# Low halves of the weights shared by two engines, and the first levels of a batch moved by a slot

### What is the reference?

```python
# B, H, S, D = 4, 8, 768, 48; DM = H*D = 384
for t in range(S):                                   # attention
    state = sigmoid(f_logit)[:, :, t, :, None] * state + k[:, :, t] (x) v[:, :, t]
    y[:, :, t] = q[:, :, t] @ state
x = y as (B, S, DM)
u = x + (x^T @ U @ V)^T                              # U (768, 32), V (32, 768)
x2 = u + relu(u @ w_ch1) @ w_ch2                     # w_ch1 (384, 1536), w_ch2 (1536, 384)
h = relu(x2 @ w_in)                                  # w_in (384, 1024)
c = conv over tokens, 3 taps per channel, of h
out = (h * sigmoid(c)) @ w_out                       # w_out (1024, 384)
```

### What was edited?

The pieces with an odd number from 7 on get their low half from VectorE, counted by a semaphore of their own (`w_lo_more`); whoever waited for the count of low halves now waits for both counts. In the first batch VectorE does level 0 of the next batch's first duo after the three `u_lo` of `mix`, where it did it before them; the other engines keep their place. The other steps of that batch's threaded attention come one slot later. In the later batches level 0 of the first duo moves from slot 1 to slot 0, and level 1 stays in slot 2. The own product of the batch after next comes behind the rounding (`split2`) of its slot. The low half of vstack is made by VectorE in step T of the last duo of batch 0, where it was made in that of the first. GpSimd's gating of k_t at level 0 has no axis of length one left.

```diff
+def on_vector(i):
+    return i >= 2 * FIRST and i % 2 == 1
+
+def low_halves(n, vector):
+    return sum(on_vector(i) == vector for i in range(n))
...
-            order += [("piece", FIRST + i) for i in range(3)] + [("mix", 0, i) for i in range(CT)]
+            order += [("piece", FIRST + i) for i in range(3)] + [("mix", 0, i) for i in range(CT)] + [("level0", DUOS)]
...
-                    s = (len(STEPS) + 1) * j + i + (st == Y and j < DUOS - 1) - (st == EVEN)
-                    if b == 0:
-                        s -= 2
-                    if s < 0:
+                    if j == 0 and (st == EVEN or (b, st) == (0, 0)):
                         continue
+                    s = (len(STEPS) + 1) * j + i + (st == Y and j < DUOS - 1) - (st == EVEN or (j, st) == (0, 0)) - (b == 0)
...
-            if b + 2 < B:
-                at.setdefault(2 * N1 + 2 * N2 - 2, []).append((n + DUOS, EVEN))
...
+            if s == 2 * N1 + 2 * N2 - 2 and b + 2 < B:
+                order.append(("att", DUOS * (b + 2), EVEN))
...
+        def weights_split(engine, n):
+            engine.wait_ge(w_lo_done, low_halves(n, False))
+            if low_halves(n, True):
+                engine.wait_ge(w_lo_more, low_halves(n, True))
...
                 if i >= STAGES:
-                    sp.wait_ge(w_lo_done, i - STAGES + 1)
+                    was = i - STAGES
+                    sp.wait_ge(w_lo_more if on_vector(was) else w_lo_done, low_halves(was + 1, on_vector(was)))
...
-                    if n < DUOS:
+                    if 0 < n < DUOS:
                         act.wait_ge(vstack_ready, 1)
-                    else:
+                    elif n >= DUOS:
...
-                elif st == T and n == 0:
+                elif st == T and n == DUOS - 1:
                     dve.wait_ge(vstack_hi, 1)
...
+            def piece(i):
+                if not on_vector(i):
+                    return
+                name, t, c, w = PIECES[i]
+                dve.wait_ge(w_hi_done, i + 1)
+                hi, lo = wsplit[name]
+                nc.vector.tensor_tensor(lo[:, t, c:c + w], stages[i % STAGES][:, 0:w], hi[:, t, c:c + w],
+                                        ALU.subtract).then_inc(w_lo_more, 1)
...
-                if kind == "att":
+                if kind == "att" and task[1:] != (DUOS, 0):
                     attention(*task[1:])
+                elif kind == "level0":
+                    attention(task[1], 0)
...
-                view = split_blocks(k, c)[:, :, 0, :]
-                nc.gpsimd.tensor_tensor(view, view, block_product(ends, c, 1), ALU.mult).then_inc(k_ready, 1)
+                view, gated_by = split_blocks(k, c)[:, :, 0, :], block_product(ends, c, 1)
+                if st == 0:
+                    view, gated_by = view[:, :, 0], split_blocks(ends, 1)[:, :, 1, 0]
+                nc.gpsimd.tensor_tensor(view, view, gated_by, ALU.mult).then_inc(k_ready, 1)
```

More of the change, by code:

```diff
@@ L386, in bass_gla_lowrank_mix_ffn_gated_conv_ffn @@
         vstack_hi, vstack_ready = sem("vstack_hi"), sem("vstack_ready")
-        w_hi_done, w_lo_done = sem("w_hi_done"), sem("w_lo_done")
+        w_hi_done, w_lo_done, w_lo_more = sem("w_hi_done"), sem("w_lo_done"), sem("w_lo_more")
         gates_ready = sem("gates_ready")
@@ L707, in first1 @@
                 if b == 0 and part == 0:
-                    pe.wait_ge(w_lo_done, PIECE_AT["ch1", CT - 1, HALF * (j // 3)])
+                    weights_split(pe, PIECE_AT["ch1", CT - 1, HALF * (j // 3)])
                 wh, wl = wsplit["ch1"]
@@ L724, in second1 @@
                 if b == 0 and part == 0:
-                    pe.wait_ge(w_lo_done, PIECE_AT["ch2", j, 0])
+                    weights_split(pe, PIECE_AT["ch2", j, 0])
                 wh, wl = wsplit["ch2"]
@@ L746, in first2 @@
                 if b == 0 and part == 0:
-                    pe.wait_ge(w_lo_done, PIECE_AT["in", CT - 1, 256 * (j // 2)])
+                    weights_split(pe, PIECE_AT["in", CT - 1, 256 * (j // 2)])
                 wh, wl = wsplit["in"]
@@ L763, in second2 @@
                 if b == 0 and part == 0:
-                    pe.wait_ge(w_lo_done, PIECE_AT["out", j, 0])
+                    weights_split(pe, PIECE_AT["out", j, 0])
                 wh, wl = wsplit["out"]
@@ L922, in out_task @@
                 if b == 0 and part == 0:
-                    act.wait_ge(w_lo_done, len(PIECES))
+                    weights_split(act, len(PIECES))
                 else:
@@ L1133, in first2 @@
                     dve.wait_ge(loaded_conv, 32)
-                    dve.wait_ge(w_lo_done, len(PIECES))
+                    weights_split(dve, len(PIECES))
                 if 2 * N2 * b + q >= 2:
@@ L1147, in _ @@
                 kind = task[0]
-                if kind == "att":
+                if kind == "att" and task[1:] != (DUOS, 0):
                     attention(*task[1:])
+                elif kind == "level0":
+                    attention(task[1], 0)
                 elif kind == "states":
                     update_states(task[1], range(2, chunks(task[1])))
+                elif kind == "piece":
+                    piece(task[1])
                 elif kind == "rank":
@@ L1201, in piece @@
             def piece(i):
+                if on_vector(i):
+                    return
                 name, t, c, w = PIECES[i]
@@ L1215, in whole @@
                 elif t == 0:
-                    pool.wait_ge(w_lo_done, len(PIECES))
+                    weights_split(pool, len(PIECES))
                     if b > 0:
```

### What did one profiled run look like?

The page is one execution under the profiler, slowest core; times in us unless marked ns, Lnnn a source line. Parts: engine busy times, 40 slices in busy tenths (PEclk is TensorE's granted clock), DMA queues, the critical chain, the costliest instruction groups (busy, mean ns, idle before and its releaser), DMA issues.

```text
span 718.5 us, 22509 instructions
## 1 busy us (share of the span) xinstructions
PE 682.6 (95%) x10076; PEld 645.2 (90%) x10076; DVE 430.8 (60%) x725; ACT 248.3 (35%) x508; POOL 282.1 (39%) x262
## 2 busy tenths in 40 slices
PE   2897899999999899999999999999999999999997
PEld 1786689998999799999999889999999989999997
DVE  6895754754787755364498765355398751122875
ACT  1044534251355322112245441312144551121553
POOL 4862677674442324151353315124164220030432
PEclk9999999999999999999999999999999999999999
DMA  8331544332002011101202110110000100000000
GB/s 206 92 93 37 126 136 135 84 90 68 3 23 79 1 57 25 46 24 25 68 2 56 46 57 3 49 42 25 24 2 2 35 34 1 0 2 1 1 34 33
DMA packets 22720, 33.47 MB, mean 47 GB/s; under 512 B 3584, under 2 KB 15616, under 8 KB 22624
## 3 DMA queue, kind: packets, MB, share of 16 engines
q1 hardware_dynamic: 21616, 30.27, 15.3%
q10 hardware_dynamic: 1008, 1.77, 1.0%
HBM read 27.31 MB, written 4.72 MB: 45 GB/s over the span
## 4 chain that ended last, share of the span: by engine, by line
PE 82%; DVE 8%; POOL 4%; issue 3%; ACT 2%; DMA 1%; ACTq 0%; DVEq 0%; POOLq 0%
PE acc L734 8%; PE att L597 7%; PE acc L735 7%; PE acc L739 7%; PE hb L715 7%; PE hb L716 7%; PE hb L717 7%; PE hb L754 4%; PE hb L756 4%; PE hb L755 4%; PE acc L773 4%; PE acc L774 4%; PE acc L778 3%; PE att L643 3%; POOL k_t L1195 2%
## 5 line engine op out<-in xcount | busy, mean ns | idle before, releaser
L1112 DVE SCALAR_TENSOR_TENSOR r_lo<-hb,r_hi 128x386 fp32r<-128x386 f32 (+1 forms) x96 | 53.6, 558 | 197.9 <-ACT r_hi L897 197.9
L897 ACT ACTIVATE r_hi<-hb 128x386 fp32r<-128x386 f32 (+1 forms) x96 | 47.2, 492 | 252.0 <-PE hb L717 252.0
L1195 POOL TENSOR_TENSOR k_t<-k_t,blocks 112x512 f32<-112x512 f32 x60 | 81.8, 1365 | 133.1 <-PE att L597 125.1
L1232 POOL TENSOR_TENSOR r_lo<-conv,r_hi 128x384 fp32r<-128x384 f32 x64 | 63.5, 994 | 138.8 <-ACT r_hi L912 138.8
L734 PE MATMUL acc<-r_hi,w_ch_hi 128*128 128x386 f32 (+1 forms) x288 | 103.1, 358 | 0.0
L715 PE MATMUL hb<-u_hi,w_ch_hi 128*128 128x386 f32 (+1 forms) x288 | 98.0, 340 | 1.1 <-POOL w_ch_lo L1205 0.9
L716 PE MATMUL hb<-u_hi,w_ch_lo 128*128 128x386 f32 (+1 forms) x288 | 97.5, 338 | 0.0
L735 PE MATMUL acc<-r_hi,w_ch_lo 128*128 128x386 f32 (+1 forms) x288 | 97.3, 338 | 0.0
L717 PE MATMUL hb<-u_lo,w_ch_hi 128*128 128x386 f32 (+1 forms) x288 | 96.9, 337 | 0.0
L1142 DVE SCALAR_TENSOR_TENSOR conv<-hb,convw,conv 128x384 f32<-128x384 f32 x128 | 79.1, 618 | 4.5
L597 PEld LDWEIGHTS att<-q_t,k_t 48*64 48x64 f32 (+3 forms) x3840 | 59.5, 134 | 22.2 <-issue 17.3
(11 more groups left out here) (141 smaller groups left out, 1257.8 us busy)
## 6 DMA issues: line engine op xcount, KB each, us to landing
v_p<-in_vn_dram SPq DMA_DIRECT2D x12, 384.0 KB, 3.7
out_dram<-ostage SPq DMA_DIRECT2D x24, 192.0 KB, 2.1
q_t<-in_qT_dram SPq DMA_DIRECT2D x21, 192.0 KB, 3.6
k_t<-in_kT_dram SPq DMA_DIRECT2D x21, 192.0 KB, 3.6
gates<-in_fT_dram SPq DMA_DIRECT2D x21, 192.0 KB, 3.5
ostage<-in_w_ch_dram SPq DMA_DIRECT2D x14, 192.0 KB, 2.9
conv<-in_w_ch_dram SPq DMA_DIRECT2D x10, 192.0 KB, 3.1
ostage<-in_w_out_dram SPq DMA_DIRECT2D x5, 192.0 KB, 2.4
```

Source lines behind the costliest of these rows:

```text
L1195: nc.gpsimd.tensor_tensor(view, view, block_product(ends, c, 1), ALU.mult).then_inc(k_ready, 1)
```

### How long did it take before?

| | before |
|---|---|
| median of 3 runs | 726.41 us (724.53 to 726.63) |
| the profiled execution, its own time | 720.29 us |
| span of that execution | 718.5 us |
| TensorE matmuls busy | 682.6 us (95%) |
| VectorE busy | 430.8 us (60%) |
| ScalarE busy | 248.3 us (35%) |
| GpSimd busy | 282.1 us (39%) |
| chain that ended last, by engine | PE 82%, DVE 8%, POOL 4%, issue 3%, ACT 2%, DMA 1% |
| granted TensorE clock | full in all 40 slices |

### What was expected?

TensorE was taken as the bound, so only its waits could be won: terms summing to 3.9 us, less 0.6 us for new VectorE waits, gave 3.3 us, to 723.1 us, between 720.4 and 726.3.

### What happened to the run time?

Faster: a run takes 1.2% less time than it did.

| | before | after |
|---|---|---|
| median | 726.03 us (724.53 to 726.63, 4 runs) | 714.97 us (714.40 to 715.42, 4 runs) |
| ratio, with its 95% interval | | 0.9881 (0.9849 to 0.9912) |
| the profiled execution, its own time | 720.29 us | 715.21 us |
| span of that execution | 718.5 us | 713.4 us |
| TensorE, VectorE, GpSimd busy | 682.6, 430.8, 282.1 us | 684.9, 438.8, 266.1 us |

By the medians the changed kernel is 11.1 us faster, 1.5%. The forecast was 3.3 us, with a range that ended at 720.4 us. A second set beside the kernel before gave 0.9887 (0.9853 to 0.9921): 715.62 against 724.54 us. The two profiled executions differ by only 5.1 us, since that of before was 6 us quicker than the median of its other runs.

The account below looks back on a forecast made before the run.

Parts of the forecast that it names:

- the pauses up to 170 us: TensorE's listed waits up to 170 us, among them 2.2 us behind one level's scores and 0.9 us at w_ch.
- a wait of 0.39 us at 260 us: TensorE's later batches: level 1 waits 0.39 us at 260 us; of this and its like, 0.3 us was taken off.
- The wait behind the scores: TensorE's 2.2 us wait behind one level's scores, after a slow VectorE scaling of q_t; 1.8 us taken off.
- small later stops: TensorE standing 0.61 us in 112 to 116 us and as much in two later stretches; a third, 0.6 us, taken off.
- Level 0 behind u: First batch: moves 2.0 us of VectorE work out of the way of u_lo; 0.4 us taken off.
- in slot 0: Later batches: 0.3 us off the 0.39 us that level 1 waits at 260 us, and its like.
- The gating without an axis of length one: GpSimd's first gating at the start: if it costs 1.04 instead of 1.49 us, 0.8 us over three duos.
- the wait at 89 us: TensorE standing 2.17 us in 88 to 92 us, the large stop, traced to VectorE's 3.12 us scaling of q_t.
- the feared waits of VectorE for ScalarE's casts of the weights: In-order VectorE stands at low halves whose ScalarE cast awaits its load, delaying r_lo and scores about 0.4 us each, some twelve times.
- VectorE's low halves: Low halves moved to VectorE: estimated 0.55 us from its eviction of that size, fitting in its idle time.
- The 729 us: End time if VectorE stands at some twelve low halves, the strongest way to slower; slower was given 0.10.

### Why was the prediction wrong in its size?

**The main cause, and the step that failed.** The sum of the prediction had no term for the move of the own products behind the rounding in the next to last slot of a batch, and that is the largest single part of the gain. GpSimd works in order: it stood in front of the gating of k_t, which waited for VectorE, while a low half that could have been made lay behind it. VectorE's convolution waited 2.99 us for that half, the sums over tokens came late, and TensorE waited 1.9 us for rstack at the first boundary of batches and 0.4 us at the second. With this edit alone the kernel ran at 0.9928 (0.9902 to 0.9953) of before; with it alone undone the changed kernel took 719.78 instead of 715.62 us. In the traces it is worth 3.8 us, of which 2.5 are waits that TensorE's list names; the other 1.3 us stand in TensorE's rows mostly as busy time and are not explained. The prediction named the pauses up to 170 us and a wait of 0.39 us at 260 us, and did not ask what the edit in the later batches set free.

**The wait behind the scores.** The prediction took 1.8 us for a later start of the levels and shared halves, and 0.6 us for small later stops. The mechanism was right and the size low. TensorE's wait of 2.2 us went, with 0.4 us left one level earlier, which is the 1.8 us; the later stops, 0.61, 0.57 and 0.63 us, shrank to one of 0.3, so that term was 1.5 us and not 0.6. In all, from the first to the 24th low half that VectorE makes of the first feed-forward (r_lo, near 84 to 180 us) the trace is 4.9 us shorter (99.87 to 94.93), of which 1.2 us come back behind it, where the levels that moved a slot now run (with the order of the levels undone that part took 474.32 instead of 475.53 us). That leaves 3.7 us. Its two causes do not add: with only the halves shared the kernel was at 0.9928, with only the order changed at 0.9942, and taking either out of the changed kernel lost 1.0 us, since each alone removes the wait of 2.2 us.

**Level 0 behind u, and in slot 0.** The prediction gave 0.4 us for taking level 0 out of the way of the low half of u, and 0.3 us for its earlier slot in the later batches. Neither shows: with level 0 ahead of u the changed kernel took 715.15 us, with the later slots as before 714.58 us, against 715.62 and 714.97. From the sums over tokens (rank_sum) to the first r_lo it is 7.9 us either way; only TensorE's wait at the first product with w_ch is 0.2 us shorter. In the later batches two waits of 0.4 us behind the scores went and two of 0.2 us behind r_lo came, and the time behind the 24th r_lo is the same within 0.1 us.

**The gating without an axis of length one.** The prediction inferred from a pair product of 1.04 us that the gating's 1.49 us would fall, and took 0.8 us off. It stayed at 1.49 us, and the edit, together with that of vstack, gave a ratio of 0.9997 (0.9972 to 1.0021). Why the two operations differ in time was not tried.

**The starting point.** The prediction subtracted waits read in an execution of 720.3 us from a median of 726.4 us and let the 6 us between them stand. In a second trace of the kernel before, of 725.0 us, the waits were the same, but TensorE's clock fell twice to its lower level, each time behind a wait, at 1.4 and 1.7 us. The kernel before has a mean of 722.1 us in its 23 runs at a granted clock of 1.000 and 724.5 us in all 88; the changed kernel 715.0 us in eight such runs of ten and 715.3 us in all ten. Split so, of the 9.3 us between the means 7.1 belong to runs with no fall on either side and 2.1 to the falls. The traces give nearly the same for the first: 4.9 + 2.5 = 7.4 us. That the two profiled executions are only 5.1 us apart in span comes from their starts: the first r_lo began at 82.28 us in that of before and at 84.29 in that of after, while in the other traces of the two kernels it began at 85.11 and 84.17; the end behind the 96th r_lo is 0.3 us longer.

**What held.** TensorE was the bound, the wait at 89 us was the right one to name, and VectorE had the room: the feared waits of VectorE for ScalarE's casts of the weights came to 6.1 us in all, and none shows among TensorE's waits. VectorE's low halves took 0.41 to 1.07 us, one of them 2.15, where the prediction estimated 0.55. The 729 us that it gave for this danger does not follow from its own 0.4 us for each of twelve halves: on top of 723.1 us they come to 727.9.

**What stays open.** Which runs lose the clock is not settled. With its waits filled the kernel before kept it in 9 of 12 runs instead of 6 of 23; with a wait of 1.6 us put into the changed kernel one run of six had a full fall; and with the wait of 1.9 us between batches put back 9 of 12 runs had none, though a fall stood behind that wait in three other traces (with only the halves shared, only the order changed, and only the gating and vstack edited). Falls stand behind waits and are fewer without them; no rule comes out of these runs.

### What carries over to other kernels?

Follow every moved line of an in-order schedule (each engine takes its tasks in a fixed order) to the tasks that stood behind it, in all repetitions of the loop: the row to look for is one engine waiting for another that itself stands in front of something unrelated. When two edits aim at one wait, price the wait once. When the profiled execution is far from the median of the runs, find out what differs before you subtract from either.

### What did the runs show of the hardware?

A wait of TensorE can cost more than its own length. In a second trace of the kernel before, behind two waits of 0.9 us close together and behind one of 2.2 us, the granted clock fell to 1.2 GHz for 3.4 us, in which a matmul of 386 columns took 0.53 us and not 0.34; each fall delayed all that followed by 1.4 to 1.7 us. With only the gating and vstack edited the fall at the wait of 2.2 us lasted 6.8 us, and that part of the trace was 2.9 us longer (102.78 against 99.87). In the first trace of the kernel before, with the same waits, there was no fall.

An operation of VectorE that reads two tiles of SBUF can take several times its length while GpSimd works, and in these traces only when GpSimd's operation began first. The kernel before has 84 scalings of q_t, all of one size. The 25 with no GpSimd operation beside them and the 25 in which one began later took 0.68 to 0.70 us; of the 34 that began while a GpSimd operation was running, 27 took more than 0.8 us and up to 3.12. The slow ones of the first feed-forward, 3.12 us at level 2 before, 2.14 at level 2 in the changed kernel and 1.95 at level 3 with only the halves shared, all began inside a low half of GpSimd's and lasted beyond its gating of k_t. The Trainium skill, "SBUF — State Buffer", section "Who interferes with whom", says that a VectorE instruction with two SBUF inputs contends with a GpSimd instruction that reads SBUF. The rows agree; why 7 of the 34 were not slowed, and which of GpSimd's instructions held up the others, was not tried.
